# Local and pooled values in one row: one load for both, pooled one round later

**Profiler page.** How to read it: one execution, slowest core, us unless ns; L and a number is a source line. 1 busy time by engine, 2 the same in 40 slices (tenths; PEclk the granted TensorE clock), 3 DMA queues, 4 the chain that set the end, 5 groups by cost and what they waited for, 6 DMA issues and landing times.

```text
span 1101.5 us, 15124 instructions
## 1 busy us (share of the span) xinstructions
PE 1062.8 (96%) x6347; PEld 822.2 (75%) x6347; DVE 500.5 (45%) x874; ACT 334.3 (30%) x742; POOL 143.6 (13%) x155
## 2 busy tenths in 40 slices
PE   7888788999999999999999999999999999999998
PEld 4656543678788878887888788878887888788887
DVE  7888731673444344433443344334433443344331
ACT  4666521521232223212321232223212321232210
POOL 5966311100020002000200020001000100011000
PEclk8998899899999999999999999999999999999999
DMA  9999599600201020102020202020201020000111
GB/s 210 258 262 293 197 405 427 238 1 0 77 16 61 1 77 7 70 1 77 1 77 1 77 1 77 1 76 1 77 1 62 15 77 1 1 0 31 47 48 48
DMA packets 16499, 93.50 MB, mean 85 GB/s; under 512 B 2352, under 2 KB 2736, under 8 KB 12336
## 3 DMA queue, kind: packets, MB, share of 16 engines
q1 hardware_dynamic: 15568, 79.96, 21.3%
q10 hardware_dynamic: 864, 12.58, 3.4%
HBM read 87.82 MB, written 4.72 MB: 84 GB/s over the span
## 4 chain that ended last, share of the span: by engine, by line
PE 86%; DVE 7%; DMA 4%; ACT 2%; SPq 1%; issue 1%; POOL 0%; DVEq 0%; POOLq 0%
PE banks L1287 24%; PE banks L1289 24%; PE banks L1288 24%; PE banks L1249 6%; DMA ring<-in_wts 2%; PE banks L1231 1%; DMA qk<-in_k 1%; DVE plT L745 1%; DVE xT L756 1%; PE banks L1120 1%; PE banks L1166 1%; ACT pd L559 1%; PE banks L1186 1%; DVE stat L719 1%; PE banks L1066 1%
## 5 line engine op out<-in xcount | busy, mean ns | idle before, releaser
L1287 PE MATMUL banks<-w_hi,h_hi 128*128 128x512 f32 x1152 | 457.0, 397 | 0.0
L1289 PE MATMUL banks<-w_hi,h_lo 128*128 128x512 f32 x1152 | 452.2, 393 | 0.0
L1288 PE MATMUL banks<-w_lo,h_hi 128*128 128x512 f32 x1152 | 449.9, 391 | 0.0
L932 DVE SCALAR_TENSOR_TENSOR h_lo<-banks,h_hi 128x512 fp32r<-128x512 f32 (+1 forms) x320 | 203.9, 638 | 472.6 <-ACT h_hi L673 472.5
L673 ACT ACTIVATE h_hi<-banks 128x512 fp32r<-128x512 f32 (+1 forms) x320 | 177.7, 556 | 607.9 <-PE banks L1249 607.9
L1287 PEld LDWEIGHTS banks<-w_hi,h_hi 128*128 128x128 f32 x1152 | 216.9, 188 | 57.7 <-issue 11.7
L1289 PEld LDWEIGHTS banks<-w_hi,h_lo 128*128 128x128 f32 x1152 | 216.5, 188 | 51.4
L1288 PEld LDWEIGHTS banks<-w_lo,h_hi 128*128 128x128 f32 x1152 | 217.0, 188 | 46.7
L511 POOL TENSOR_TENSOR w_lo<-ring,w_hi 128x512 fp32r<-128x512 f32 x32 | 49.6, 1567 | 767.6 <-ACT w_hi L666 767.2
L1249 PE MATMUL banks<-cT,tst 128*128 128x512 f32 (+1 forms) x320 | 121.3, 381 | 0.7 <-DVE h_lo L932 0.6
L956 DVE SCALAR_TENSOR_TENSOR acc<-banks,prob,acc 128x512 f32<-128x512 f32 x126 | 93.6, 743 | 18.2 <-PE banks L1289 18.2
(11 more groups left out here) (149 smaller groups left out, 561.7 us busy)
## 6 DMA issues: line engine op xcount, KB each, us to landing
ring<-in_wts SPq DMA_DIRECT2D x16, 2048.0 KB, 7.7
ring4b<-in_wts SPq DMA_DIRECT2D x6, 2048.0 KB, 17.2
ring4a<-in_wts ACTq DMA_DIRECT2D x4, 2048.0 KB, 13.6
ring4a<-in_wts SPq DMA_DIRECT2D x4, 2048.0 KB, 12.1
vwin<-in_vwin SPq DMA_DIRECT2D x16, 384.0 KB, 9.6
qk<-in_q SPq DMA_DIRECT2D x16, 288.0 KB, 7.5
qk<-in_k SPq DMA_DIRECT2D x32, 144.0 KB, 8.5
vraw<-in_vpool SPq DMA_DIRECT2D x16, 288.0 KB
```

The lines of the kernel that those rows point to most:

```text
L932: e.scalar_tensor_tensor(out=h_lo[:, g % 2, f, 0:w], in0=z_bank(g, f)[:, 0:w], scalar=0.0, in1=h_hi[:, g % 2, f, 0:w], op0=ALU.max, op1=AL ...
L1287: e.matmul(b[:, :], h_hi[:, g % 2, f, tile], w2_hi[:, f, :], start=(f == 0), stop=False)
L1288: e.matmul(b[:, :], h_hi[:, g % 2, f, tile], w2_lo[:, f, :], start=False, stop=False)
L1289: got = e.matmul(b[:, :], h_lo[:, g % 2, f, tile], w2_hi[:, f, :], start=False, stop=(f == FT - 1))
```

**Old kernel.**

| | us |
|---|---|
| time, median of 3 | 1103.29 (1102.34 to 1106.91) |
| the profiled execution's own time | 1103.26 |
| its span | 1101.5 |
| PE busy | 1062.8 (96%) |
| DVE busy | 500.5 (45%) |
| ACT busy | 334.3 (30%) |
| POOL busy | 143.6 (13%) |

**Computes.**

```python
def attention(q, k, v):              # 4 x 8 heads, 576 positions, head size 64
    q_d, k_d, v_d = (a.reshape(B, H, S // 4, 4, D).mean(axis=3) for a in (q, k, v))
    out_d = softmax(scale * q_d @ k_d.T) @ v_d            # pooled by four, 144 x 144
    mask = np.abs(pos[:, None] - pos[None, :]) < 4
    out_local = softmax(np.where(mask, scale * q @ k.T, -1e9)) @ v
    return np.repeat(out_d, 4, axis=2) + out_local

def moe(x, phi, w1, w2):             # 2304 x 512, 8 experts, 4 slots each, hidden 1024
    logits = x @ phi
    d, c = softmax(logits, axis=0), softmax(logits, axis=1)
    slots = (d.T @ x).reshape(8, 4, 512)
    out = [np.maximum(slots[e] @ w1[e], 0) @ w2[e] for e in range(8)]
    return c @ np.concatenate(out)

def moe2(x, w_gate, w1, w2):         # P: exp of the gate, 8 rounds of row and column scaling
    return sum(P[:, e:e + 1] * (np.maximum(x @ w1[e], 0) @ w2[e]) for e in range(8))

result = moe2(moe(attention(q, k, v)))
```

**Patch.** Both layouts of the values now lie in one tile and one array of rows: 768 floats of spans on all 128 partitions, and behind them 1024 floats in rows of four on the lower 72. The load of a pair is two transfers, split by partitions instead of by layout: the lower 72 rows of 1792 floats, and the upper 56 of 768. The load waits for both readers of its buffer, and is asked for where the spans were before. GpSimd pools the values of pair r - 1 in round r, where it pooled those of pair r before.

```diff
+VWIN = NB * P
+VROW = VWIN + 2 * POOL * P
...
-    vwin = sb(attn, "vwin", [P, NVW, NB, P])
-    vraw = sb(attn, "vraw", [SPH, NVR, POOL, 2, P])
+    val = sb(attn, "val", [P, NV, VROW])
...
+    vwin = [val[:, n, 0:VWIN].rearrange("p (g d) -> p g d", g=NB) for n in range(NV)]
+    vraw = [val[0:SPH, n, VWIN:VROW].rearrange("p (r h d) -> p r h d", r=POOL, h=2) for n in range(NV)]
...
-        def load_vraw(i):
-            if i >= NVR:
-                on.wait_ge(v_pooled, i - NVR)
-            e.dma_start(vraw[:, i % NVR, :, :, :], vpool_d[i, :, :, :, :]).then_inc(vraw_in[i % NVR].sem, 16)
-
-        def load_vwin(i):
-            m = i % NVW
-            if i >= NVW:
-                on.wait_ge(pv_done, i - NVW)
-            e.dma_start(vwin[:, m, :, :], vwin_d[i, :, :, :]).then_inc(vwin_in[m].sem, 16)
+        def load_v(i):
+            n = i % NV
+            if i >= NV:
+                on.wait_ge(v_pooled, i - NV)
+                on.wait_ge(pv_done, i - NV)
+            e.dma_start(val[0:SPH, n, :], v_d[i, 0:SPH, :]).then_inc(v_in[n].sem, 16)
+            e.dma_start(val[SPH:P, n, 0:VWIN], v_d[i, SPH:P, 0:VWIN]).then_inc(v_in[n].sem, 16)
...
         load_qk(1)
-        load_vraw(0)
-        load_vwin(0)
+        load_v(0)
         load_qk(2)
         for i in range(1, 3):
-            load_vraw(i)
-            load_vwin(i)
+            load_v(i)
...
         for r in range(PAIRS):
             if r + 3 < PAIRS:
                 load_qk(r + 3)
-                load_vraw(r + 3)
             if 3 <= r + 1 < PAIRS:
-                load_vwin(r + 1)
+                load_v(r + 1)
...
         def pool_v(i):
-            on.wait_ge(vraw_in[i % NVR], i)
+            on.wait_ge(v_in[i % NV], (i, 1))
...
             if r + 1 < PAIRS:
                 pool_qk(r + 1)
-            if r < PAIRS:
-                pool_v(r)
+            if r:
+                pool_v(r - 1)
...
         def values(i):
-            on.wait_ge(vwin_in[i % NVW], i)
+            on.wait_ge(v_in[i % NV], (i, 1))
```

More of the change, by code:

```diff
@@ L38 @@
 assert FT * D == UNIT and sum(n for _, n in CHUNKS) == TT
-NQK, NVW, NVR, NQP, NVP, NSM, NPL, NPT, WARM = 3, 3, 3, 2, 3, 3, 2, 2, 4
+NQK, NV, NQP, NVP, NSM, NPL, NPT, WARM = 3, 3, 2, 3, 3, 2, 2, 4
 V_LAG, MIX_LAG = 2, 3
@@ L134, in dense_plan, with program @@
     return plan
-def program(nc, q_d, k_d, vwin_d, vpool_d, wts_d, phi_d, gate_d, ident_d, sel_d, mask_d, out_d):
+def program(nc, q_d, k_d, v_d, wts_d, phi_d, gate_d, ident_d, sel_d, mask_d, out_d):
     F32, F32R, BF16 = mybir.dt.float32, mybir.dt.float32r, mybir.dt.bfloat16
@@ L252, in program @@
     qk_in = [mark(f"qk{n}", [(i, a) for i in range(n, PAIRS, NQK) for a in range(3)], 16) for n in range(NQK)]
-    vwin_in = [mark(f"vwin{n}", range(n, PAIRS, NVW), 16) for n in range(NVW)]
-    vraw_in = [mark(f"vraw{n}", range(n, PAIRS, NVR), 16) for n in range(NVR)]
+    v_in = [mark(f"v{n}", [(i, a) for i in range(n, PAIRS, NV) for a in range(2)], 16) for n in range(NV)]
     unit_in = [mark(f"weights{n}", [u for u in range(2 * SOFT) if UNIT_SLOT[u] == n], 16) for n in range(len(slots))]
@@ L469, in pool_v @@
         def pool_v(i):
-            on.wait_ge(vraw_in[i % NVR], i)
+            on.wait_ge(v_in[i % NV], (i, 1))
             if i:
                 on.wait_ge(v_pooled, i - 1)
-            e.tensor_tensor(v_half[:, :, :, :], vraw[:, i % NVR, 0:2, :, :], vraw[:, i % NVR, 2:4, :, :],
+            e.tensor_tensor(v_half[:, :, :, :], vraw[i % NV][:, 0:2, :, :], vraw[i % NV][:, 2:4, :, :],
                             ALU.add).then_inc(v_halved.sem, 1)
@@ L1066, in values @@
                     e.matmul(bank[MIXED[gb]][rr, 0:2 * SQ].rearrange("p (j c) -> p j c", j=QUADS)[:, :, at:at + BQ],
-                             vwin[:, i % NVW, g, rr], plT[:, i % NPT, NB * hd + g, :, 0:BQ],
+                             vwin[i % NV][:, g, rr], plT[:, i % NPT, NB * hd + g, :, 0:BQ],
                              start=True, stop=True, tile_position=(0, DH * hd))
@@ L1324 @@
     vwin = np.where(inside[None, :, :, :, None], v2[:, np.clip(key, 0, S - 1), :], np.float32(0)).reshape(
-        PAIRS, P, NB, P)
-    vpool = v2.reshape(PAIRS, 2, SPH, POOL, P).transpose(0, 2, 3, 1, 4)
+        PAIRS, P, VWIN)
+    vpool = v2.reshape(PAIRS, 2, SPH, POOL, P).transpose(0, 2, 3, 1, 4).reshape(PAIRS, SPH, VROW - VWIN)
+    values = np.zeros((PAIRS, P, VROW), np.float32)
+    values[:, :, :VWIN], values[:, :SPH, VWIN:] = vwin, vpool
     w1s = [a.reshape(E, KT, P, FF).transpose(0, 2, 1, 3).reshape(E, P, UNIT) for a in (moe_w1, moe2_w1)]
@@ L1335 @@
     mask = np.where(seen, 0.0, -MASKED).astype(np.float32).reshape(P, NB * BK)
-    arrays = {"q": heads_t(q), "k": heads_t(k), "vwin": vwin, "vpool": vpool,
+    arrays = {"q": heads_t(q), "k": heads_t(k), "v": values,
               "wts": wts, "phi": tall(moe_phi), "gate": tall(moe2_w_gate),
```

**Forecast.** Bounds where the change acts: transfers at the start, then a few GpSimd rounds, then the softmax chain of VectorE, ScalarE and TensorE. Sum: 1103.3 - 0.7 (fewer packets), other terms 0, = 1102.6 us, range 1100.3 to 1105.0.

**Effect.** Run time went up by 1.1%.

| | before | after |
|---|---|---|
| median, us | 1105.10 (1102.34 to 1107.99, 4 runs) | 1116.34 (1114.20 to 1120.90, 4 runs) |
| span of the profiled execution, us | 1101.5 | 1114.0 |
| its time, us | 1103.26 | 1115.77 |
| granted clock, mean | 0.978 | 0.975 |

The ratio is 1.0114 with an interval of 1.008 to 1.0147: the kernel became some 12.6 us slower by the ratio (the two medians lie 11.2 us apart). The forecast was 1102.6 us, range 1100.3 to 1105.0.

What follows compares the result with a forecast made beforehand.

Steps and rivals of the forecast that it cites:

- Attention's end passes its delay on nearly one for one: End of attention: its last values let the remaining weights load (137.15 us), passing gain or loss on nearly one for one.
- 216 fewer packets save 0.7 us: Three pairs ahead of the early keys: 216 packets fewer, 0.1 us each fixed, over 16 engines: 1.4 us at best, -0.7 taken.
- the term for the spread: Loads ahead of the early keys: 7168-byte rows may sit unevenly on the engines, about halving the 1.4 us gain.
- Only the landing of these early keys lies on the path: Start: of the change's effects, only the -0.7 us on the keys GpSimd starts on at 25.92 us counts.
- TensorE does not wait for the later pooled values: Attention: values pooled one GpSimd round later are still ready 2.6 us before TensorE takes pair 1: 0 us.
- Loads asked for later are still early enough: Attention: later loads of values are still asked for a round and more ahead of use: 0 us.
- The way to the other side: Merged transfer late or GpSimd slips; TensorE waits 0.6 us in each of 16 rounds: 1113 us; slower by over 0.5%: 0.05.

**Why the prediction was wrong.**

The main cause, outright: the change cut the transfers of values by partitions, into 72 and 56 rows, and a transfer of 72 rows runs on 12 of the 16 DMA engines, one of 56 on 14. Attention keeps these engines full (a DMA share of 0.96 at 273 GB/s between 36 and 120 us), so what the busiest engines carry sets when things land. It went from 49.2 to 55.3 kB of values a pair, if the 12 engines are among the 14, while the engines together moved 246 GB/s in that stretch instead of 273. The kernel before with nothing changed but its 128-row transfer cut into 72 and 56 rows took 1112.07 us, 7.7 us more than uncut in the same session; the changed kernel with the cut moved to partition 80, where both parts go on 16 engines, was back at the time before (ratio 1.0010). The clock is no rival: TensorE was granted 0.94 of it in that stretch before and 0.92 after, and 0.90 to 0.92 in the three variants that lost nothing. The changed kernel with short packets had 0.81 in its traced execution, so a part of its loss may be the clock's; the kernel before with the cut at 72 had 0.90 and lost as much.

| variant | values a pair on the busiest engines | GB/s, 36 to 120 us | ratio to before |
|---|---|---|---|
| changed, cut at 80 rows | 45.1 kB | 262 | 1.0010 |
| kernel before | 49.2 kB | 273 | 1 |
| kernel before, rows of four asked for and pooled a round later | 49.2 kB | 275 | 1.0004 |
| changed, transfers by layout again | 49.2 kB | 265 | 0.9984 |
| kernel before, spans cut into 72 and 56 rows | 55.3 kB | 250 | 1.0067 |
| changed, short packets, cut at 72 | 55.3 kB | 244 | 1.0063 |
| changed kernel | 55.3 kB | 246 | 1.0114 |
| changed, cut at 88 rows | 69.6 kB | 242 | 1.0175 |

The rates are of one execution each. A rough sum gives the order of size and not the amounts. Queries and keys put 36.9 kB a pair on each engine, and the six weight loads beside attention 786 kB in all, so the busiest engines went from 2163 to 2261 kB, 4.5% more; on about 120 us of full transfer queue that is 5.4 us, an estimate. Measured were 7.5 and 7.7 us with short packets, but 12.6 us in the changed kernel. For the cut at 88 rows the sum has 15% and 18 us, and 18.4 were measured; for the cut at 80 it promises a gain of 3.6 us, and none was measured.

Point by point:

- **Attention's end passes its delay on nearly one for one: right.** The weights were asked for 13.3 us later, and the span grew by 12.5 us. In all eight kernels traced the span ended 962.6 to 965.9 us after that moment.
- **216 fewer packets save 0.7 us: wrong, in sign too.** The landing of the keys that GpSimd waits for near the start, those of pair 3, grew from 13.14 to 14.65 us. The estimate took 0.1 us of every packet as fixed, and no run shows that. In the trace a row of 7168 bytes took 455 ns in the median, against 248 + 172 = 420 ns for the rows of 4096 and 3072 that it replaces; the quickest took 269 ns, against 156 + 119 = 275. Nearly all of a packet's time goes with its bytes, and merging saved at best 6 ns.
- **The step that failed** is the term for the spread: that the longer rows might "sit unevenly on the engines" was counted as halving a gain of 1.4 us, in the first three pairs alone. The uneven spread was a loss, and acts on every pair: without it, in the changed kernel cut at 80 rows, the 12.6 us were gone.
- **Only the landing of these early keys lies on the path: wrong.** In the kernel before with its transfer cut into 72 and 56 rows GpSimd began on them at 25.19 us, 0.7 us earlier than before, and 7.7 us were lost all the same; with the rows of four asked for and pooled a round later it began 3.3 us earlier and nothing was gained. The DMA share of 0.96 between 36 and 120 us in the profile before says where the loss came from: transfers had no room there. After, GpSimd waited 25.9 us for values in eight rounds. It does its work in one order, so the normalising behind the pooling was late too, and VectorE's transposes waited 9.0 us for that.
- **TensorE does not wait for the later pooled values: nearly right.** It waited 0.9 us for them, once; for the landing of values it waited 3.7 us, in three places. In the kernel before, with only the rows of four asked for and pooled a round later, the ratio was 1.0004.
- **Loads asked for later are still early enough: right where the spread is even.** With the late asking kept and the transfers by layout, GpSimd waited 1.0 us for values, and the ratio was 0.9984.
- **The way to the other side had the right event and the wrong reason.** It named a merged transfer that lands late and 1113 us, but gave it 1 chance in 20 and had no mechanism for the lateness. That 1113 came near 1116 is luck: it was made of TensorE waiting 0.6 us for pooled values in each of 16 rounds, and it waited 0.9 us once. The rule behind an uneven spread is one of the Trainium skill, in "DMA: Bandwidth & Descriptors", under "Why a DMA increments its semaphore by 16 and not by 1": the engines of a transfer are the largest number up to 16 that divides its rows. The traces agree, with 12 engines counted for 72 rows, 14 for 56, 16 each for 80 and 48, and 21 for 88 and 40 together.

Open: with short packets the uneven spread costs 0.63 and 0.67%, with the changed kernel's long ones 1.14%. That long packets add to the loss where the spread is uneven is likely by these numbers, but not settled, and why they would is not shown. Where the spread is even, long packets showed no loss. The two losses with short packets were measured with one transfer of values more a pair, and what that alone costs was not measured.

**What to carry to other kernels.**

Where transfers share a full set of DMA engines, cut them into numbers of rows that are multiples of 16, or pad to one: here 8 rows of zeros nobody reads took the whole loss away, though they are 0.5 MB more to load. Before merging or splitting a transfer, work out the bytes on the busiest engine, not the bytes or the packets in all. And a DMA share near 1 through a stage is a warning that a worse spread there can cost time, even if the chain of waits names only compute; a wait for a transfer alone does not say so, as GpSimd waited 12.6 us for values with the cut at 80 rows and nothing was lost.

**What the runs showed of the hardware.**

- A transfer of 72 rows closed with 12 small packets, 56 with 14, 80 and 48 with 16 each, and 88 and 40 with 21 together. The profile gives landing times only for transfers on 16 engines; a missing figure, as with the loads in rows of four before, was a sign of an uneven spread that could be read ahead of the change. It is no proof: with the transfers by layout again, the 128 rows have none either, beside 72 rows that count on the same semaphore.
- Packets took far longer in attention than they can: the median row of 2304 bytes took about 140 ns against 91 ns for the quickest, of 7168 bytes 455 against 269, while a weight row of 16384 bytes took 611 ns once attention was over. The DMA engines moved 218 GB/s, all busy, between 12 and 26 us, and 429 GB/s between 144 and 156 us. Why they are slow there was not tried.
